# Retention attention, top-1 mixture and squared-ReLU MLP on one core: when the first four weight slabs are loaded, and what TensorE does while it waits

### Which function is being tuned?

```python
# attention with a decaying state, B=2, H=8, S=768, D=64
for t in range(S):
    state = gamma * state + outer(k[t], v[t])
    y[t] = scale * q[t] @ state
x = y as rows                                   # 1536 x 512
# mixture: 8 experts, 512 -> 1024 -> 512, each token to its best expert
expert_idx = argmax(x @ w_gate); gate_w = softmax(...)[expert_idx]
y = relu(x[expert's tokens] @ w1[e]) @ w2[e]    # first `capacity` tokens of each
out = gate_w * y                                # in token order
# MLP 512 -> 2048 -> 512
h = relu(out @ w_in)
return (h * h) @ w_out                          # 1536 x 512, float32
```

### Which lines change?

The first two slabs are issued in tiles 5 and 7 and split from tile 7 (8 on VectorE) on; slabs three and four are issued by SyncE once the last rows have been stored. The row buffer `x_rows` and its semaphores go from two to four. TensorE makes products that nothing reads: 32 small ones ahead of the first tile, and 3, 5, 2, 24 and 2 of 128x512 at five places behind the last tile.

```diff
-        x_rows = sb("x_rows", [P, 2, DM], F32)
+        x_rows = sb("x_rows", [P, 4, DM], F32)
...
-        row_sent = [sem(f"row_sent{i}") for i in range(2)]
+        row_sent = [sem(f"row_sent{i}") for i in range(4)]
... (SyncE)
             send_rows(NT - 1)
+            sp.wait_ge(row_sent[(NT - 1) % 4], 16 * NT // 4)
+            for j in (2, 3):
+                sp.dma_start(stage[:, j, :], slabs[j * P:(j + 1) * P, :]).then_inc(slab_landed[j], 16)
             sp.wait_ge(token_sent, 16 * NT)
... (ScalarE)
             def copy_rows(t):
-                i = t % 2
+                i = t % 4
...
-                if t >= 2:
-                    act.wait_ge(row_sent[i], 16 * (t // 2))
+                if t >= 4:
+                    act.wait_ge(row_sent[i], 16 * (t // 4))
...
-                if 2 <= t < 6:
-                    load_slab(t - 2)
+                if t in (5, 7):
+                    load_slab((5, 7).index(t))
...
-                if 6 <= t < 10:
-                    j, half = (t - 6) // 2, slice(t % 2 * SLAB // 2, (t % 2 + 1) * SLAB // 2)
+                if t in (7, 8, 10, 11):
+                    n = (7, 8, 10, 11).index(t)
+                    j, half = n // 2, slice(n % 2 * SLAB // 2, (n % 2 + 1) * SLAB // 2)
                     act.wait_ge(slab_landed[j], 16)
... (VectorE)
-                if 7 <= t < 11:
-                    split_first(t - 7)
+                if t >= 8:
+                    split_first(t - 8)
... (TensorE)
+            pe.wait_ge(ones_ready, 1)
+            for _ in range(32):
+                nc.tensor.matmul(ps[:, 4, 0:P], ones[:, :], ones[:, :], start=True, stop=True)
             for t in range(NT):
...
+            def spin(n):
+                for _ in range(n):
+                    nc.tensor.matmul(ps[:, 0, :], w_hi[:, 0, 0:P], w_hi[:, 0, 0:BANK], start=True, stop=True)
+
+            pe.wait_ge(split_done, 1)
+            spin(3)
             route(NT - 1)
             first_rows(NT - 2)
             logits(NT - 1)
+            spin(5)
             rank_rows(NT - 1)
+            spin(2)
             first_rows(NT - 1).then_inc(first_ready, 1)
...
+            spin(24)
             transpose_slots(1)
+            spin(2)
             pe.wait_ge(plan_ready, 1)
```

More of the change, by code:

```diff
@@ L351, in send_rows @@
                 sp.wait_ge(rows_copied, t + 1)
-                sp.dma_start(x_all[t * P:(t + 1) * P, :], x_rows[:, t % 2, :]).then_inc(row_sent[t % 2], 16)
+                sp.dma_start(x_all[t * P:(t + 1) * P, :], x_rows[:, t % 4, :]).then_inc(row_sent[t % 4], 16)
             load_kq(0)
@@ L457, in _ @@
             scatter(NT - 2)
-            for i in range(2):
-                pool.wait_ge(row_sent[i], 16 * NT // 2)
+            for i in range(4):
+                pool.wait_ge(row_sent[i], 16 * NT // 4)
             pool.wait_ge(row_first_ready, 1)
```

### What does the profiler show before the change?

How to read it: one execution, slowest core, us unless ns; L and a number is a source line. 1 busy time by engine, 2 the same in 40 slices (tenths; PEclk the granted TensorE clock), 3 DMA queues, 4 the chain that set the end, 5 groups by cost and what they waited for, 6 DMA issues and landing times.

```text
span 525.5 us, 8803 instructions
## 1 busy us (share of the span) xinstructions
PE 492.0 (94%) x3081; PEld 431.2 (82%) x3081; DVE 282.0 (54%) x519; ACT 267.2 (51%) x426; POOL 136.4 (26%) x123
## 2 busy tenths in 40 slices
PE   5986964999999999999999999999999999999993
PEld 4875853999999999999888888888888888888882
DVE  3764877788688778877663233434334235342111
ACT  3534654766767677577563353453434337333211
POOL 1414332210110110580142121352212235122212
PEclk9998995999999999999999999999999999999997
DMA  8999921674764764866642322226223222100002
GB/s 285 366 344 284 187 82 46 275 281 168 271 251 172 272 237 159 277 233 160 240 166 104 132 80 82 87 76 236 80 80 106 99 115 92 67 0 0 0 0 80
DMA packets 20708, 82.36 MB, mean 157 GB/s; under 512 B 6608, under 2 KB 6864, under 8 KB 13520
## 3 DMA queue, kind: packets, MB, share of 16 engines
q1 hardware_dynamic: 17104, 70.54, 39.3%
q0 software_dynamic: 3008, 7.36, 3.8%
q10 hardware_dynamic: 576, 4.19, 2.5%
HBM read 75.72 MB, written 6.36 MB: 156 GB/s over the span
## 4 chain that ended last, share of the span: by engine, by line
PE 86%; issue 5%; DMA 3%; POOL 1%; DVE 1%; ACT 1%; SPq 1%; DVEq 0%; POOLq 0%; ACTq 0%
PE ps L315 49%; PE ps L335 19%; PE ps L337 9%; PE ps L998 2%; PE ps L1084 1%; PE ps L989 1%; PE ps L981 1%; DMA cap_i<-capacity 1%; PE ps L1008 1%; PE ps L1025 1%; DMA x_all<-x_rows 1%; DMA slot_rows<-x_all,row_block 1%; ACT w_hi L536 1%; PE ps L1019 1%; POOL out L493 1%
## 5 line engine op out<-in xcount | busy, mean ns | idle before, releaser
L315 PE MATMUL ps<-w_hi,h_split 128*128 128x512 f32 x384 | 125.0, 389 | 0.0
L703 DVE TENSOR_TENSOR w_lo<-stage,w_hi 128x2048 fp32r<-128x2048 f32 x46 | 104.6, 2289 | 33.2 <-ACT w_hi L536 33.2
L315 PE MATMUL ps<-x_split,w_hi 128*128 128x512 f32 x384 | 118.3, 389 | 0.7 <-DVE x_split L924 0.7
L488 POOL TENSOR_TENSOR square<-relu 128x512 f32<-128x512 f32 x48 | 64.2, 1336 | 190.3 <-ACT relu L670 190.0
L536 ACT ACTIVATE w_hi<-stage 128x2048 fp32r<-128x2048 f32 x54 | 102.2, 1907 | 11.8 <-PE ps L315 11.8
L938 DVE TENSOR_TENSOR h_split<-square,h_split 128x512 fp32r<-128x512 f32 x48 | 33.2, 692 | 134.8 <-POOL square L488 134.8
L670 ACT ACTIVATE relu<-ps 128x512 f32<-128x512 f32 x48 | 28.6, 596 | 130.3 <-PE ps L315 130.3
L315 PEld LDWEIGHTS ps<-x_split,w_hi 128*128 128x128 f32 x384 | 72.0, 188 | 16.0 <-DVE x_split L924 1.0
L315 PEld LDWEIGHTS ps<-w_hi,h_split 128*128 128x128 f32 x384 | 72.1, 188 | 14.9
L335 PE MATMUL ps<-x_split,w_hi 128*128 128x440 f32 x256 | 81.1, 377 | 1.2 <-DVE x_split L830 1.2
L335 PE MATMUL ps<-h_split,w_hi 128*128 128x440 f32 x256 | 80.1, 372 | 0.5 <-DVE w_lo L703 0.5
(11 more groups left out here) (126 smaller groups left out, 506.8 us busy)
## 6 DMA issues: line engine op xcount, KB each, us to landing
stage<-slabs SPq DMA_DIRECT2D x52, 1024.0 KB, 4.8
y_sorted<-tiles_in SPq DMA_DIRECT2D x21, 512.0 KB, 8.7
stage<-slabs ACTq DMA_DIRECT2D x4, 1024.0 KB, 11.5
x_all<-x_rows SPq DMA_DIRECT2D x12, 256.0 KB, 8.3
y_sorted<-tiles_in SPq DMA_DIRECT2D x4, 256.0 KB, 6.5
cst<-consts SPq DMA_DIRECT2D x1, 549.0 KB, 6.3
slot_rows<-x_all,row_block POOLq DMA_INDIRECT x16, 4.7
row_next<-slot_token SPq DMA_DIRECT2D x14, 0.5 KB, 2.5
```

Source lines behind the costliest of these rows:

```text
L315: done = nc.tensor.matmul(out_ap, w[a], x[b], start=first and n == 0, stop=last and n == 2)
L488: nc.gpsimd.tensor_tensor(square[:, f % 2, :], relu[:, f % 2, :], relu[:, f % 2, :], ALU.mult).then_inc(f_square, 1)
L703: nc.vector.tensor_tensor(w_lo[:, j, :], stage[:, j, :], w_hi[:, j, :].bitcast(F32), ALU.subtract).then_inc(split_done, 1)
```

### How long did it take before?

| what | before |
|---|---|
| median of 3 runs | 527.6 us (526.06 to 530.3) |
| the profiled execution: its time, its span | 527.33 us, 525.5 us |
| TensorE busy, whole span | 492.0 us (94%) |
| TensorE busy, 0 to 100 us | 76.8 us |
| granted clock, 75 to 80, 80 to 85, 85 to 90 us | 0.87, 0.50, 0.50 |
| DMA engines' busy share, 10 to 20, 20 to 30, 30 to 40 us | 1.02, 1.01, 1.02 |
| slabs issued by ScalarE: each, issue to landing | 1024 KB, 11.5 us |
| tile inputs issued by SyncE: each, issue to landing | 512 KB, 8.7 us |

### What was predicted before the run?

The prediction took tiles 0 to 11 as bound by TensorE at 5.17 us per tile, and all after the first expert as TensorE-bound. Sum: 527.6 - 6.2 - 2.8 + 2.2 = 520.8 us, range 517.0 to 525.0.

### What happened to the run time?

Faster: a run takes 0.77% less time than it did.

The changed kernel takes 523.9 us (median of 18 runs, 522.66 to 528.54) against 528.4 us before (18 runs, 525.55 to 533.32). The medians lie 4.5 us apart; the ratio is 0.9923, 95% interval 0.9901 to 0.9946, so 0.8% faster. The profiled execution spans 522.1 us, 3.4 less than before.

The account below looks back on a forecast made before the run.

Parts of the forecast that it names:

- its step on the clock: Behind the last rows' store: unread products hold the clock; minus 2.2 us at the first expert, about 0.6 in transposes.
- the one for the gather: After the last rows' store: two slabs start at the same time as the gather, costing an estimated 2.2 us.
- the largest term: Attention stage, 40 to 45 us: moving the four slabs from tiles 2 to 5 removes TensorE's gap, minus 6.2 us.
- this stretch: First expert's products at half clock, 88.11 to 92.50 us: 4.4 us, claimed to halve, minus 2.2 us.
- the transposes ahead of it: Transposes ahead of the first expert's products: claimed to save about 0.6 us with the clock held.

### Why was the prediction right in the total and wrong in its step on the clock?

Forecast were 520.8 us in 517 to 525, a gain of 6.8 us over the 527.6 us of three runs; measured are 523.9 us against 528.4, a gain of 4.5 us. That is 0.8% (interval 0.5 to 1.0), where the forecast had put 0.64 on more than 1% and 0.31 on a change within 1%. The mechanism that carries the gain is the forecast one; the term for the clock was wrong, and the one for the gather too small. The total lies in the range because the range was wide enough and the largest term larger than forecast, not because the terms were right.

**Main cause: the first expert's four slabs no longer stand in front of the tile loads.** Before, they were issued in tiles 2 to 5, and TensorE did 0.34 us of work between 40 and 45 us while the DMA engines were full. With the slabs' places changed alone (two row buffers, no unread products) it did 4.77 us there, and the last routing product came at 68.8 us and not at 73.8. The forecast put 6.2 us on it. From the first to the last routing product, which leaves out that executions start their first tile up to 1.9 us apart, it took 62.0 us before, 55.0 in the changed kernel, and 55.6 to 56.5 in the five others in which the first two slabs were issued in tiles 5 and 7: a gain of 5.5 to 7.0 us. This step was right.

Its size came out near partly by luck. The forecast took one period of 5.17 us for all ten, 51.7 us, and what was missing to them for one gap. But two of the ten, where one sequence ends and the next begins, take 4.7 and 4.3 us, so ten without a loss are 50.1 us, and the kernel before lost 7.7, in two places (1.8 and 6.0 us). Against that not all of it came back: 0.7 us were still lost in the changed kernel, 1.3 to 2.3 in the five others. The one mistake made the term too small, the other too large.

The most plausible rival was not the cause: ScalarE waited 11.3 us for row buffers whose store had not landed, and this wait lay behind the smaller loss, but with four buffers alone the wait went and the losses only moved (the smaller from 1.8 to 0, the larger from 6.0 to 7.1 us, and 0.5 new between them), and the time stayed (529.3 us, ratio 0.9996, 0.9962 to 1.0029). Whether the buffers add something once the slabs have moved is open by the time, with ratios of 0.998 without and 0.994 with them and intervals that overlap; the traces show nothing of it (56.1 and 56.2 us for the stage). And by its time alone the kernel with only the slabs moved (527.3 us, 0.9947 to 1.0014) isn't apart from the one before; with four buffers added it is (526.1 us, ratio 0.9936, 0.9907 to 0.9965), and what names the cause is the chain in both traces.

**Given back: the two slabs behind the last store run beside the gather.** The forecast put 2.2 us on that, an estimate of less than half their 5.2 us of DMA time. The gather took 7.4 us in place of 4.8, so 2.6 us, and with these loads cut to 1/32 of their bytes it took 4.8 us again. The mechanism was right and the size nearly so. Not foreseen was what hangs on it, another 0.8 us: before, the first half of the rows landed 1.4 us ahead of the second and was transposed and split meanwhile; now both are released together, and from rows landed to the first expert product it is 3.2 us and not 2.4. The Trainium skill, "DMA: Bandwidth & Descriptors", section "Queues, rings and completion order", says that each DMA engine takes turns between the queues that have work, a packet at a time. The trace agrees in kind: the gather, on GpSimd's queue, was held for 2.6 us and not for the whole 5.2 us of the two slabs, which SyncE had begun to issue 0.9 us ahead of it. No run takes the turns apart from other ways in which two transfers can share the engines.

**The step that failed: that the unread products hold the clock until the rows are there, so that "this stretch halves, minus 2.2 us, and the transposes ahead of it save about 0.6".** The forecast fitted the 24 products (5.3 us; measured 5.7) into the wait as it was before, and in another sentence lengthened that same wait by 2.2 us, without joining the two. The products ended at 75.8 us, the granted clock fell to 0.50 at 80, the rows came at 82.3, and the transpositions ran at half clock. Where the wait was short again, with the two late slabs cut to 1/32 of their bytes, the same 24 products ended 1.2 us ahead of the first rows and the clock stayed at 1.00. What is left in the changed kernel, 0.9 us from the first expert product to the next transpositions, comes from the clock rising about 1.3 us after the first of these products, where before it took 4.2. With all unread products left out the whole took 526.1 us, between 0.7 us (by the ratios) and 2.2 us (by the medians) more than with them, and more than that the products did not bring.

**And the term was too large even with the clock held.** With 48 products in place of 24 in the wait for the rows the clock stayed at 1.00 through to the first expert, and yet from its first product to the next transpositions it was 16.1 us, as with 24 (17.0 before), and the time 524.7 us. There, ScalarE splits the third slab for 1.91 us between the first two parts of the hidden layer; TensorE at full speed runs out of free banks and waits 1.0 us for the sums behind that split (0.4 us with 24). The forecast halved TensorE's own time in a stretch in which another engine is close behind it.

In sum: -7.1 us up to the last routing product in the profiled execution, against -6.2 forecast; +3.7 us behind it, against -0.6 forecast. That is 3.4 us between the two profiled executions, and 4.5 between the medians. Of the 3.7 us the gather is 2.6, the way from the landed rows to the first expert product 0.8, and the clock gives back 0.9. Another 1.0 is the last rows' store, 5.6 us in this one execution and 4.4 to 4.6 in the four others with the same or fewer transfers beside it: not an effect of the change, as far as these traces show.

### What carries over to other kernels?

Bulk loads that are not needed yet cost this kernel 5.5 to 7 us where a ring of small loads lived from the same DMA engines; but wherever they are moved to, look up what is in flight there: behind the last store they held the gather up by 2.6 us, and in the last two tiles the store itself (7.1 us for 4.5). Filler work that is to hold the clock has to be sized by the wait as the change leaves it, not as the old trace shows it. A floor is added up from the tiles as they are: one period times ten hid that two of them are shorter. And a stretch at half clock gives back half of its length only if no other engine's fixed work stands right behind TensorE's.

### What did the runs show of the hardware?

The granted clock outlasts the end of the work for some time, and comes back late too. In the changed kernel TensorE did nothing between 75.8 and 82.3 us. Its stretches of 1 us (length; busy us of PE, PEld, DVE, ACT, POOL; granted clock; DMA share; GB/s):

```profile
79.00:80.00 1.00, 0.00 (x0) 0.00 (x0) 0.00 (x0) 0.00 (x0) 0.00 (x0) 0.98 0.95 397
80.00:81.00 1.00, 0.00 (x0) 0.00 (x0) 0.00 (x0) 0.00 (x0) 0.00 (x0) 0.50 1.02 406
...
86.00:87.00 1.00, 1.00 (x5) 0.93 (x5) 0.86 (x5) 0.14 (x1) 0.00 (x0) 0.61 0.00 0
87.00:88.00 1.00, 1.00 (x8) 0.96 (x8) 0.90 (x7) 0.37 (x2) 0.00 (x0) 1.00 0.11 1
```

The fall from 2.4 to 1.2 GHz comes at 80, the return at about 86.8, after 4.5 us in which TensorE worked nearly without a stop, the two unread products between transpositions and expert among them. In the kernels without unread products TensorE stood still there for 1.2 us, and the clock came back 4.1 us (only the slabs moved) and 5.5 us (with four buffers too) after the first expert product, not 1.3. So the two products there, 1.2 us long, were probably of some use where 24 earlier ones were not in time; no run leaves out these two alone. The Trainium skill, "TensorE: Matmul & The Clock Gate", section "Why this matters for your kernels", warns of idle gaps between bursts of products; the trace agrees, with the fall in a gap of 6.5 us.

A store of 256 KB took 4.4 to 4.6 us with the DMA engines almost empty, once 5.6 us with as little beside it, and 7.11 us with two slabs of 1 MB issued in the two tiles ahead of it, although they had been issued first and the engines were busy only 0.44 of the time from 70 to 75 us in that kernel, and at most 0.01 from 75 to 77 us, though the store was there only at 77.55:

```profile
70.00:75.00 5.00, 4.85 (x25) 3.51 (x25) 3.90 (x25) 5.00 (x4) 0.56 (x1) 1.00 0.44 59
...
75.00:76.00 1.00, 1.00 (x6) 0.84 (x5) 0.90 (x4) 1.00 (x2) 0.00 (x0) 1.00 0.01 4
76.00:77.00 1.00, 1.00 (x7) 0.81 (x6) 0.86 (x7) 1.00 (x1) 0.00 (x0) 1.00 0.00 0
```

Why the store is that late with the engines idle was not followed up.
